# A fused attention and two-MoE kernel: reordered loads in its attention stage

## What was changed

The four gate loads move from SyncE's program to the start of ScalarE's, so that they go through ScalarE's queue. SyncE asks for values and keys of batches 0 to 2 earlier in its order. The ten noise loads, which stood before batch 2, are issued two at a time after the loads of batches 3 to 7. The buffers and their waits stay as they were.

```diff
             keys_in(0)
             queries_in(0)
-            for m, g, o in ((0, w_gate, 0), (0, w_noise, E), (1, w_gate2, 0), (1, w_out2, E)):
-                sp.dma_start(gates[:, m, :, o:o + E],
-                             g.rearrange("(c p) e -> p c e", p=P)).then_inc(gates_loaded, 16)
             values_in(0)
             keys_in(1)
+            values_in(1)
             tails_in(0)
-            values_in(1)
+            keys_in(2)
             queries_in(1)
-            for a in range(2):
-                ... four noise loads of 128-byte rows and one of 32-byte rows
-            for b in range(2, B):
+            values_in(2)
+            tails_in(1)
+            queries_in(2)
+            for b in range(3, B):
                 keys_in(b)
                 if b % 2 == 0:
                     tails_in(b // 2)
                 queries_in(b)
                 values_in(b)
+                for a in range(2):
+                    noise_in(a, b - 3)
...
+            for m, g, o in ((0, w_gate, 0), (0, w_noise, E), (1, w_gate2, 0), (1, w_out2, E)):
+                act.dma_start(gates[:, m, :, o:o + E],
+                              g.rearrange("(c p) e -> p c e", p=P)).then_inc(gates_loaded, 16)
             act.wait_ge(gates_loaded, 64)
             act.wait_ge(consts_pool, CONSTS)
```

More of the change, by code:

```diff
@@ L315, in tails_in, with noise_in @@
                                  q[2 * pair + a, :, RQ * P:S].rearrange("h p d -> p h d")).then_inc(tail_loaded, 16)
+            def noise_in(a, g):
+                nz_of = nz[:].rearrange("p (g j) e -> p g j e", j=PR)
+                noise_of = noise.rearrange("(g a s) e -> g a s e", a=2, s=S)
+                if g < B // 2:
+                    j = a * (RQ + 1)
+                    sp.dma_start(nz_of[:, g, j:j + RQ, :], noise_of[g, a, 0:RQ * P, :]
+                                 .rearrange("(p r) e -> p r e", r=RQ)).then_inc(noise_loaded, 16)
+                else:
+                    sp.dma_start(nz_of[a * HP:(a + 1) * HP, :, RQ, :], noise_of[:, a, RQ * P:S, :]
+                                 .rearrange("g p e -> p g e")).then_inc(noise_loaded, 16)
             keys_in(0)
             queries_in(0)
-            for m, g, o in ((0, w_gate, 0), (0, w_noise, E), (1, w_gate2, 0), (1, w_out2, E)):
-                sp.dma_start(gates[:, m, :, o:o + E],
-                             g.rearrange("(c p) e -> p c e", p=P)).then_inc(gates_loaded, 16)
             values_in(0)
             keys_in(1)
+            values_in(1)
             tails_in(0)
-            values_in(1)
+            keys_in(2)
             queries_in(1)
-            nz_of = nz[:].rearrange("p (g j) e -> p g j e", j=PR)
-            noise_of = noise.rearrange("(g a s) e -> g a s e", a=2, s=S)
-            for a in range(2):
[L330 to L335, removed]
-            for b in range(2, B):
+            values_in(2)
+            tails_in(1)
+            queries_in(2)
+            for b in range(3, B):
                 keys_in(b)
```

## What the kernel has to compute

```python
# q, k, v: (8 batches, 8 heads, 576, 64), float32; Sp = 72
k_p = k.reshape(B, H, Sp, 8, D).mean(axis=3)
v_p = v.reshape(B, H, Sp, 8, D).mean(axis=3)
attn = softmax(q @ k_p.T / sqrt(D))
x = (attn @ v_p).transpose(0, 2, 1, 3).reshape(4608, 512)
# MoE 1: 8 experts, 512 -> 1024 -> 512
noisy = x @ w_gate + log1p(exp(x @ w_noise)) * noise     # noise: (4608, 8)
x = sum over the top 2 of softmax weight * (relu(x @ w1[e]) @ w2[e])
# MoE 2: top 1, scaled by its probability and a sigmoid output gate
```

## The kernel as it stood

| what | value |
|---|---|
| median of 3 runs | 2075.43 us (2071.71 to 2090.28) |
| the profiled execution | 2043.44 us, span 2041.8 us |
| PE busy | 1877.3 us, 92% of the span |
| GpSimd / DVE / ScalarE busy | 869.3 / 634.7 / 470.3 us |
| DMA of the main queue (q1) | 105.09 MB, 18.1% of 16 engines' span |

### Profiler output for the unedited kernel

How to read it: one execution, slowest core, us unless ns; L and a number is a source line. 1 busy time by engine, 2 the same in 40 slices (tenths; PEclk the granted TensorE clock), 3 DMA queues, 4 the chain that set the end, 5 groups by cost and what they waited for, 6 DMA issues and landing times.

```text
span 2041.8 us, 37014 instructions
## 1 busy us (share of the span) xinstructions
PE 1877.3 (92%) x9941; PEld 1554.7 (76%) x9942; DVE 634.7 (31%) x1529; ACT 470.3 (23%) x812; POOL 869.3 (43%) x813
## 2 busy tenths in 40 slices
PE   7988837999999999999999999995798996899997
PEld 5878724888888888888888888774686885788886
DVE  4666696222222222222222222104521221122221
ACT  3434400222222222222222222221021221122221
POOL 3654602627263362724527272250055665534410
PEclk8988968999999999999999999997698998999999
DMA  8656711424233242423325242262023332222200
GB/s 178 192 160 183 259 71 36 99 46 107 61 93 68 62 107 42 106 56 78 86 38 130 42 108 45 26 207 62 17 82 101 101 104 85 95 80 69 67 31 11
DMA packets 100648, 183.24 MB, mean 90 GB/s; under 512 B 19260, under 2 KB 27452, under 8 KB 100608
## 3 DMA queue, kind: packets, MB, share of 16 engines
q1 hardware_dynamic: 67808, 105.09, 18.1%
q0 software_dynamic: 24672, 58.75, 13.7%
q10 hardware_dynamic: 8128, 18.88, 2.8%
HBM read 137.05 MB, written 51.12 MB: 92 GB/s over the span
## 4 chain that ended last, share of the span: by engine, by line
PE 86%; DVE 7%; issue 3%; DMA 1%; ACT 1%; POOL 1%; DVEq 0%; POOLq 0%; ACTq 0%
PE psS L1137 11%; PE psS L1139 11%; PE psS L1138 11%; PE psQ L1137 11%; PE psQ L1139 11%; PE psQ L1138 11%; PE psT L1164 5%; PE psO L1101 3%; PE psX L1128 3%; PE psT L1041 1%; PE psS L1064 1%; PE psS L1115 1%; PE psO L1200 1%; PE psO L1000 1%; DVE ksum L671 1%
## 5 line engine op out<-in xcount | busy, mean ns | idle before, releaser
L1137 PE MATMUL psS<-W,xh 128*128 x976 | 394.2, 404 | 38.9 <-POOL W L432 33.1
L1137 PE MATMUL psQ<-W,hh 128*128 x976 | 393.0, 403 | 3.6 <-DVE hl L894 3.6
L1139 PE MATMUL psS<-W,xl 128*128 x976 | 384.6, 394 | 0.0
L1138 PE MATMUL psS<-W,xh 128*128 x976 | 384.0, 393 | 0.0
L1139 PE MATMUL psQ<-W,hl 128*128 x976 | 382.6, 392 | 0.0
L1138 PE MATMUL psQ<-W,hh 128*128 x976 | 380.7, 390 | 0.0
L894 DVE TENSOR_TENSOR hl<-psT,hh 128x512 fp32r<-128x512 f32 x244 | 157.3, 686 | 633.2 <-ACT hh L621 633.2
L432 POOL TENSOR_TENSOR W<-raw,W 128x512 f32 x256 | 354.1, 1423 | 0.0
L481 POOL DMA_INDIRECT x<-y,scol x79 | 125.6, 1590 | 518.1 <-issue 263.1
L1137 PEld LDWEIGHTS psS<-W,xh 128*128 128x128 f32 x976 | 185.8, 190 | 75.5 <-issue 40.6
L471 POOL DMA_INDIRECT xg<-x,gcol x122 | 128.0, 1049 | 258.7 <-issue 131.4
(11 more groups left out here) (181 smaller groups left out, 2032.8 us busy)
## 6 DMA issues: line engine op xcount, KB each, us to landing
raw<-in_moe_w_dram SPq DMA_DIRECT2D x256, 256.0 KB, 2.6
kraw<-in_k_dram SPq DMA_DIRECT2D x8, 1152.0 KB
vraw<-in_v_dram SPq DMA_DIRECT2D x8, 1152.0 KB
x<-zeros SPq DMA_DIRECT2D x36, 256.0 KB, 3.0
x2t<-x ACTq DMA_DIRECT2D x36, 256.0 KB, 2.7
qb<-in_q_dram SPq DMA_DIRECT2D x8, 1024.0 KB, 9.1
x<-xa ACTq DMA_DIRECT2D x16, 512.0 KB, 4.4
xg<-x,gcol POOLq DMA_INDIRECT x122
```

The lines of the kernel that those rows point to most:

```text
L1137: pe.matmul(o, a, hi, start=(c == 0), stop=False)
L1138: pe.matmul(o, a, lo, start=False, stop=False)
L1139: last = pe.matmul(o, b_, hi, start=False, stop=(c == count - 1))
```

## Expected

It took PE to hold the time, with DVE at the opening and some batch boundaries, and everything waiting first for the first key load. 2075.4 - 4 + 1 gave about 2072 us, range 2056 to 2086.

## On the chip

Run time went up by 2.1%.

| | before | after |
|---|---|---|
| median | 2075.43 us (2067.12 to 2090.28, 5 runs) | 2090.93 us (2076.76 to 2092.07, 5 runs) |
| profiled execution | 2043.44 us, span 2041.8 us | 2076.76 us, span 2075.1 us |
| mean granted TensorE clock of the profiled run | 0.952 | 0.932 |

The granted clock is a share of 2.4 GHz: 1.00 is 2.4 GHz and 0.50 is 1.2 GHz. Of the 33 runs of the kernel before that were timed beside the experiments, 6 took 2036 to 2053 us at a mean clock of 0.949 to 0.954, and the other 27 took 2067 to 2087 us at 0.928 to 0.937, with a median of 2073.72 us. The ratio of the changed kernel to the kernel before is 1.0208, with a 95% interval of 1.0137 to 1.0279, and the two medians alone give 2090.93 / 2075.43 = 1.0075; the first leaves most runs of the longer kind out of the kernel before, whereas all five runs of the changed kernel are of that kind, at 0.929 to 0.932.

What follows compares the result with a forecast made beforehand.

Steps and rivals of the forecast that it cites:

- The price of the late gates: Opening of the attention: gates sharing the DMA engines with the first bulk loads may come some microseconds later, costing about 1 us.
- The sum: Whole kernel: 2075.4 us, less 4 us for the later values load, plus 1 us for the gates, about 2072 us.
- the strongest way to slower: Opening: the gates' small rows land ten microseconds later, holding the first keys and all behind them, for about 2082 us.
- The expected gain: Third values load after the start's backlog: lands some 6 us sooner, GpSimd's sum ends before the keys step, saving about 4 us.
- the stalls from the next batch on: From batch 4 on: order of keys, queries and values and their waits unchanged, so the stalls stay; no size given.
- The first values were not late: Opening: no DMA between DVE's diff and first values sum, so asking ten microseconds sooner brings nothing.
- the noise cost nothing late: Noise loads issued later: not needed until routing, so they cost nothing.

## Afterwards

### Why the prediction was wrong

The prediction was 2072 us, slightly faster, with 2086 us as its upper end; the change made the kernel slower, 2090.93 us. **The main cause is the move of the gate weights to ScalarE's queue.** There the last of the four small loads took 18.97 us to land in place of 3.9 us, and ScalarE, which copies the gates ahead of the first keys, handed those to PE at 24.35 us in place of 16.12 us. Two disturbances had to be taken out to see its price: the clock of the second MoE's gate stage (held up by three fill matmuls, of zeros, before each step) and DVE's key sums that run on top of GpSimd's value sums (kept apart by one more wait on GpSimd). In kernels with both edits the whole change costs 10.2 us (2047.53 against 2037.29 us), and with the gate loads alone put back it costs nothing that the runs can tell (2037.31 us). In the kernels as they are, putting the gate loads back brought 2081.56 us, still 8 us above the 2073.72 us of like runs of the kernel before.

*The price of the late gates was mis-sized.* The sum put it at 1 us, and named ten microseconds only as the strongest way to slower, at 2082 us. That mechanism was the right one and its size was right too: the gates landed 9.5 us later, 8.2 us of that reached the first keys, and 10 us the first expert product. In the kernel before, the gates went through the same queue as the bulk loads and came in their turn. In the changed kernel 2.2 MB of keys and queries were asked for just before them on the other queue, and, since SyncE no longer issued the gates first, 2.3 MB of values and keys beside them, at 1.83 and 4.52 us in place of 11.99 and 13.11 us; the last of them came after 19 us. The queue of their own and the bulk that is asked for sooner come together with the move, and no run parts them. The first keys did not suffer: their sum began at 10.51 us, against 10.63 us before.
The Trainium skill, page "DMA: Bandwidth & Descriptors", section "Queues, rings and completion order", says that each DMA engine takes turns between the queues that have work, a packet at a time. The late landing agrees with that, though no run here shows the turns themselves.

*The expected gain was real, but it was no gain of the change.* The prediction expected the values of the fourth batch to land sooner after they are asked for, and a 5.00 us key step to shrink, for 4 us. It did so in the profiled execution: asked for at 76.88 us, they were summed from 89.48 us, 12.6 us later in place of 17.7, and that batch's last two key sums fell from 5.61 to 2.37 us. The prediction also said that the stalls from the next batch on would stay; in the same execution the next one was gone (from 9.75 to 2.50 us), and in an execution of the changed kernel with fill matmuls added, which stand far behind the attention, it was back, at 8.74 us. These steps depend on which of the two engines comes first, and a shift of 4 us of GpSimd's sum (127.03 against 122.92 us) went with the difference. Worked out as a steady gain, they were a throw of dice. With one more wait on GpSimd that keeps them apart, the kernel before falls from 2061.26 to 2037.29 us (both with the clock held), and the earlier values and keys and the later noise are then worth nothing (2037.31 us).
The Trainium skill, page "SBUF — State Buffer", section "Who interferes with whom", says that a DVE instruction with two SBUF inputs contends with a GpSimd instruction that reads SBUF, and that the port pair they share is locked for one of them at a time. The trace agrees: a key sum that takes 1.21 us undisturbed, begun 0.23 us after GpSimd's 4.52 us sum, took 5.37 us, and ended 1.08 us after it.

*The clock of a far stage was not seen.* The table before showed a profiled run of 2043 us and timed runs of 2072 to 2090 us, and the prediction made nothing of that. The two traces differ by 33.3 us, and nearly all of it lies in the second MoE's gate stage (85.2 against 118.9 us), where in the trace after the granted clock fell from 1.00 to 0.50, that is from 2.4 to 1.2 GHz; what makes it fall in one execution and not in another is not shown. With three fill matmuls before each step both kernels kept 2.4 GHz there. So the measured ratio of 1.0208 is not one cost: 10 us are the gates; some 6 us more, of the 16 between the kernels with the fills alone (2077.48 against 2061.26 us), are put down to overlaps that fell worse, because the wait that keeps them apart takes 30.0 us off the changed kernel and 24.0 us off the other, but no run isolates them one by one; and the rest compares runs that kept the clock with runs that did not. Whether the change makes the clock fall more often is open: by the mean clock of the runs it fell in 27 of 33 runs of the kernel before, and in all 5 of the changed one, which chance alone would give about one time in three. It also fell in all 8 runs of the two kernels that move only the gates or only the other loads.

*What held.* The first values were not late, so asking for them ten microseconds sooner brought nothing, and the noise cost nothing late: both stand in the kernel with the gate loads back, which takes the time of the kernel before once the clock is held and the sums are kept apart (2037.31 against 2037.29 us). Without that wait the same moves cost 8 to 10 us, and a new overlap shows in the trace: the second batch's last two key sums take 5.61 us in place of 1.29 us.

### What to carry to other kernels

Here a small load that the first step waits for was early in the same queue as the bulk, ahead of what it should beat; on a second queue its last part took 18.97 us to land in place of 3.9 us, and an engine that waits for it in program order held up all that stands behind. Before two schedules of a kernel are compared, look in the trace for steps of one operation and shape with lengths far apart (0.68 and 5.00 us here), take the collision out, and compare then. And when runs of one kernel spread over 47 us (2043 to 2090 us here), find the stage that makes the spread before forecasting an effect of 5.

### What was not expected of the hardware

The second MoE's gate stage, with 36 small tiles, runs at either level of the clock with the same program: 85.2 us at 2.4 GHz, or 118.9 us when the clock fell at 1352 us and did not come back before the stage ended, with PE busy without a gap from 1360 to 1430 us. Six fill matmuls a tile in place of two went with a mean clock of 0.948 or more in every run of the kernels that had them, and cost less than the drop does (the stage took 103.0 us with them): the kernel before took 2061.26 us with them and 2073.64 us without, timed side by side.

Waiting was faster than not waiting. GpSimd, told to hold its value sums back until DVE's key sums were done, ended the attention 27.0 us earlier (first expert product at 318.98 us in place of 346.02 us), although the key sums stretched by overlap had cost DVE itself less than 20 us (41.53 us on their tile, against 2.29 + 8 x 1.21 + 16 x 0.68, about 23 us, undisturbed). The PE idle in those stalls had also lost its clock, 0.77 on the mean between 110 and 140 us of the kernel before, which may be part of the rest.
